# Order of the attention stages inside the first MLP of an attention and two-MLP kernel

### What is the reference?

```python
# attention, q k v: (2, 8, 768, 64), block = 32, window = 16
k_sum = k.reshape(B, H, nb, block, D).max(axis=3)
v_sum = v.reshape(B, H, nb, block, D).mean(axis=3)
scores_l = scale * np.matmul(q, k.transpose(0, 1, 3, 2))        # kept where |i - j| < 16
scores_s = scale * np.einsum('bhsd,bhnd->bhsn', q, k_sum) + np.log(block)
scores_all = np.concatenate([np.where(mask_l, scores_l, -1e9), scores_s], axis=-1)
a = softmax(scores_all)
x = np.matmul(a, np.concatenate([v, v_sum], axis=2))            # then (1536, 512)
# first MLP, w_in (512, 2048), w_out (2048, 512)
h = x @ w_in
x = (np.maximum(h, 0.0) + alpha * np.minimum(h, 0.0)) @ w_out
# second MLP
h = x @ w_in2
P = a[0] + a[1] * h + a[2] * h**2 + a[3] * h**3
Q = 1.0 + np.abs(b[0]) * np.abs(h) + np.abs(b[1]) * h**2
out = (P / (Q + 1e-06)) @ w_out2
```

### What does the change do?

The stages get other places in the tables. SC of a job is issued in the last step of the job before it, right behind the PV of that job, from job 6 on; NM follows in the job's own first step, TR in its second, PV in its fourth. KQ of a job is issued in the second step of the job before it. Stages in the tables now carry how many jobs ahead they are. PV of the jobs 5 to 15 writes the bank hid[0] and no longer the bank that the scores use, so TensorE waits for VectorE's low part of the step before ahead of PV, and for PV's result to be read ahead of the hidden products of the next step. The keys of job 6 are loaded ahead of weight group 6, the keys of job 8 ahead of the second block sums of the values.

```diff
--- before.py
+++ after.py
@@ -65,10 +65,11 @@
 
 
     KQ, KX, SC, NM, TR, PV, AV, SU, HD, WI, WO = range(11)
-    SLOTS = {(0, 0): [KQ], (1, 1): [SC, NM], (2, 1): [TR], (3, 0): [PV]}
-
-    SOON = {(0, 2): [KQ], (2, 0): [SC], (2, 2): [NM], (3, 0): [TR], (3, 2): [PV]}
-
+    SLOTS = {(0, 0): [(NM, 0)], (1, 0): [(TR, 0)], (1, 2): [(KQ, 1)], (3, 0): [(PV, 0), (SC, 1)]}
+
+    SOON = {(0, 2): [(KQ, 0)], (2, 0): [(SC, 0)], (2, 2): [(NM, 0)], (3, 0): [(TR, 0)], (3, 2): [(PV, 0)],
+            (4, 0): [(KQ, 0)], (5, 0): [(SC, 0)], (5, 2): [(NM, 0)], (6, 0): [(TR, 0)],
+            (6, 2): [(KQ, 1)], (7, 0): [(PV, 0), (SC, 1)]}
 
     FIRST_PE = [(0, KQ), (0, KX), (1, KQ), (0, SC), (1, KX), (1, SC), (2, KQ), (0, AV), (0, TR), (2, KX), (3, KQ),
                 (1, AV), (2, SC), (1, TR), (3, KX), (2, AV), (0, PV), (3, SC), (2, TR), (1, PV), (3, AV), (3, TR),
@@ -250,9 +251,9 @@
 
             if c == NCH:
                 return []
-
-            slots = SOON if c == 1 and f < 4 else SLOTS
-            return [(c * NPAIR + f // 4, stage) for stage in slots.get((f % 4, n), [])]
+            found = SOON.get((f, n), []) if c == 1 and f < 8 else SLOTS.get((f % 4, n), [])
+            here = c * NPAIR + f // 4
+            return [(here + ahead, stage) for stage, ahead in found if here + ahead < JOBS]
 
         def pair_mask(j, n):
             return 0 if (half(j) == 0 and n == 0) else 2 if (half(j) == 1 and n == UP - 1) else 1
@@ -263,6 +264,14 @@
         def banks(j):
 
             return [att, hid, acc[0:2], acc[2:4]][j] if j < NPAIR else att
+
+        def values_bank(j):
+
+            return banks(j)[0] if j <= NPAIR else hid[0]
+
+        def values_step(j):
+
+            return (chunk(j) - 1) * FT + FT // NPAIR * pair(j) + 3
 
         w_in_v = [w.rearrange("(k p) (f c) -> p f k c", p=P, c=P) for w in (w_in1, w_in2)]
         w_out_v = [w.rearrange("(f p) m -> p f m", p=P) for w in (w_out1, w_out2)]
@@ -418,17 +427,19 @@
             load_keys(5)
             load_w(0, 5)
             load_values(5)
+            load_keys(6)
             load_w(0, 6)
-            load_keys(6)
             load_w(0, 7)
             sp.dma_start(ab[:, 0:4], a_coef.rearrange("(o n) -> o n", o=1).broadcast_to([P, 4])).then_inc(consts_loaded, 16)
             sp.dma_start(ab[:, 4:6], b_coef.rearrange("(o n) -> o n", o=1).broadcast_to([P, 2])).then_inc(consts_loaded, 16)
             load_v_blocks(0)
             load_values(6)
             load_keys(7)
+            load_values(7)
+            load_keys(8)
             load_v_blocks(1)
-            load_values(7)
-            for j in range(NPAIR + 4, JOBS):
+            load_values(8)
+            for j in range(NPAIR + 5, JOBS):
                 load_keys(j)
                 load_values(j)
             for n in range(FT // WG):
@@ -598,7 +609,7 @@
                     act.wait_ge(pe_v, j + 1)
                     if c >= 2:
                         act.wait_ge(pe_h, (c - 1) * FT)
-                    copy(x_hi[:, c % 2, p, :], bk[0][:, 0:CH]).then_inc(act_x, 1)
+                    copy(x_hi[:, c % 2, p, :], values_bank(j)[:, 0:CH]).then_inc(act_x, 1)
 
             def slot(c, f, n):
 
@@ -752,7 +763,7 @@
                     dve.transpose(kt[:, s, :, 0:KW], src).then_inc(dve_kt, 1)
                     if half(j) == 0:
                         other = g_neg[:, :]
-                        dve.wait_ge(dve_h, (chunk(j) - 1) * FT + FT // NPAIR * p + 1)
+                        dve.wait_ge(dve_h, values_step(j - 1) - 1)
                         dve.transpose(other, k_raw[:, KB:KB + QB, :].rearrange("p b c -> p (b c)")).then_inc(dve_kt, 1)
                         dve.wait_ge(dve_kt, j - NPAIR + late(j))
                         dve.tensor_reduce(maxima[:, 0:QB].rearrange("p (u b) -> p u b", b=QT // BLOCK),
@@ -800,7 +811,7 @@
                                           prec[:, s, us].unsqueeze(2).broadcast_to([P, UP, KU]), ALU.mult).then_inc(dve_p, 1)
                 elif stage == PV:
                     dve.wait_ge(act_x, j + 1)
-                    dve.tensor_tensor(x_lo[:, chunk(j) % 2, p, :], bk[0][:, 0:CH], x_hi[:, chunk(j) % 2, p, :].bitcast(F32),
+                    dve.tensor_tensor(x_lo[:, chunk(j) % 2, p, :], values_bank(j)[:, 0:CH], x_hi[:, chunk(j) % 2, p, :].bitcast(F32),
                                       ALU.subtract).then_inc(dve_x, 1)
 
             def slot(c, f, n):
@@ -926,7 +937,8 @@
                         pe.wait_ge(act_k, j + 1)
                         pe.wait_ge(act_q, j + 1)
                     else:
-                        pe.wait_ge(dve_x, before + 1)
+                        if j <= NPAIR + 1:
+                            pe.wait_ge(dve_x, before + 1)
                         pe.wait_ge(act_pt, 2 * before + 2)
                     pe.wait_ge(dve_ks, j + 1)
                     for u in range(UNITS):
@@ -955,12 +967,14 @@
                         pe.wait_ge(act_su, j + 1)
                     else:
                         pe.wait_ge(v_loaded[s], 96 * ((j - NPAIR) // 2 + 1))
+                        if j > NPAIR:
+                            pe.wait_ge(dve_g, values_step(j))
                     pe.wait_ge(act_pt, 2 * (j + 1))
                     for u in range(UNITS):
                         for h in range(2):
                             rows, tokens = slice(h * QT, (h + 1) * QT), slice((u % 2) * QT, (u % 2 + 1) * QT)
                             values = vw0[0:KU, u, 2 * p + h, :] if first else vw[0:KU, s, u, h, :]
-                            last = pe.matmul(bk[0][rows, u * QT:(u + 1) * QT], values, pt[0:KU, s, h * UP + u // 2, tokens],
+                            last = pe.matmul(values_bank(j)[rows, u * QT:(u + 1) * QT], values, pt[0:KU, s, h * UP + u // 2, tokens],
                                              start=True, stop=True)
                     last.then_inc(pe_v, 1)
 
@@ -989,6 +1003,9 @@
                     pe.wait_ge(dve_x, max(pairs[-1] + 1, 2))
                 elif f == 0:
                     pe.wait_ge(dve_x, NPAIR * (c + 1))
+                elif f % 4 == 0 and i // 4 + NPAIR - 1 > NPAIR and c < NCH - 1:
+
+                    pe.wait_ge(dve_x, i // 4 + NPAIR)
                 if c == 0:
                     pe.wait_ge(pool_w_in, f + 1)
                 if i >= 2:
```

### What did one profiled run look like?

How to read it: one execution, slowest core, us unless ns; L and a number is a source line. 1 busy time by engine, 2 the same in 40 slices (tenths; PEclk the granted TensorE clock), 3 DMA queues, 4 the chain that set the end, 5 groups by cost and what they waited for, 6 DMA issues and landing times.

```text
span 612.8 us, 10693 instructions
## 1 busy us (share of the span) xinstructions
PE 601.3 (98%) x3959; PEld 560.8 (92%) x3959; DVE 428.4 (70%) x977; ACT 298.7 (49%) x742; POOL 197.0 (32%) x221
## 2 busy tenths in 40 slices
PE   8879999999999999999999999999999999999997
PEld 7679999999999999999999898998999989989996
DVE  3856566665775656645555699878977888877875
ACT  3955543233222332223333686557665675566564
POOL 4564639200000000001223474343343443443441
PEclk9979999999999999999999999999999999999999
DMA  8999925323321122003433200001000100001001
GB/s 200 208 252 214 211 38 95 63 47 66 64 47 29 30 52 49 3 5 100 138 112 107 91 1 1 2 1 51 2 2 0 49 5 1 1 0 52 1 1 51
DMA packets 96563, 37.43 MB, mean 61 GB/s; under 512 B 70960, under 2 KB 89920, under 8 KB 96320
## 3 DMA queue, kind: packets, MB, share of 16 engines
q1 hardware_dynamic: 96512, 36.75, 25.8%
HBM read 32.71 MB, written 3.15 MB: 58 GB/s over the span
## 4 chain that ended last, share of the span: by engine, by line
PE 92%; SPq 5%; DVE 1%; DMA 1%; issue 1%; ACT 0%
PE acc L973 15%; PE acc L975 15%; PE acc L974 14%; PE hid L973 11%; PE hid L975 11%; PE hid L974 11%; PE att L973 4%; PE att L975 4%; PE att L974 4%; PE att L963 2%; PE att L935 2%; SPq L339 2%; PE att L942 1%; SPq L277 1%; SPq L299 1%; DMA w_out_raw<-in_moe_w_out_dram 1%
## 5 line engine op out<-in xcount | busy, mean ns | idle before, releaser
L973 PE MATMUL hid<-x_hi,w_in_hi 128*128 128x384 f32 x384 | 130.6, 340 | 3.1 <-DVE g_lo L819 3.1
L975 PE MATMUL hid<-x_hi,w_in_lo 128*128 128x384 f32 x384 | 130.3, 339 | 0.0
L974 PE MATMUL hid<-x_lo,w_in_hi 128*128 128x384 f32 x384 | 129.7, 338 | 0.0
L527 POOL TENSOR_TENSOR w_out_lo<-w_out_raw,w_out_hi 128x512 fp32r<-128x512 f32 x32 | 41.3, 1295 | 211.1 <-ACT w_out_hi L558 210.9
L558 ACT ACTIVATE g_hi<-hid 128x384 fp32r<-128x384 f32 x96 | 48.4, 504 | 91.8 <-PE acc L975 84.6
L548 POOL TENSOR_SCALAR qpart<-habs,ab 128x384 f32<-128x384 f32 x64 | 43.9, 686 | 143.0 <-ACT poly L702 142.3
L973 PE MATMUL acc<-g_hi,w_out_hi 128*128 128x384 f32 x256 | 89.5, 350 | 0.0
L974 PE MATMUL acc<-g_lo,w_out_hi 128*128 128x384 f32 x256 | 86.3, 337 | 0.0
L975 PE MATMUL acc<-g_hi,w_out_lo 128*128 128x384 f32 x256 | 86.2, 337 | 0.0
L973 PEld LDWEIGHTS hid<-x_hi,w_in_hi 128*128 128x128 f32 x384 | 72.7, 189 | 4.8 <-issue 3.4
L975 PE MATMUL acc<-w_out_hi,g_lo 128*128 128x512 f32 x192 | 76.1, 396 | 0.0
(11 more groups left out here) (162 smaller groups left out, 1133.3 us busy)
## 6 DMA issues: line engine op xcount, KB each, us to landing
w_in_raw<-in_moe_w_in_dram SPq DMA_DIRECT2D x32, 256.0 KB, 4.2
w_out_raw<-in_moe_w_out_dram SPq DMA_DIRECT2D x16, 512.0 KB, 4.4
vw<-in_v_dram SPq DMA_DIRECT2D x32, 120.0 KB, 5.8
out_dram<-out_sb SPq DMA_DIRECT2D x12, 256.0 KB, 2.0
q_raw<-in_q_dram SPq DMA_DIRECT2D x48, 48.0 KB, 2.2
k_raw<-in_k_dram SPq DMA_DIRECT2D x44, 52.0 KB, 2.2
vs_raw<-in_v_dram SPq DMA_DIRECT2D x2, 768.0 KB, 7.3
k_raw<-in_k_dram SPq DMA_DIRECT2D x20, 48.0 KB, 2.1
```

The costliest lines, as they stand in the source:

```text
L527: pool.tensor_tensor(w_out_lo[:, f, :], w_out_raw[:, f, :], w_out_hi[f][:, :].bitcast(F32), ALU.subtract).then_inc(pool_w_out, 1)
L973: pe.matmul(dst, lhs[0], rhs[0], start=start, stop=False)
L974: pe.matmul(dst, lhs[0], rhs[1], start=False, stop=False)
L975: return pe.matmul(dst, lhs[1], rhs[0], start=False, stop=stop)
```

### How fast was the old version?

| what | value |
|---|---|
| time, median of 3 runs | 614.32 us (610.55 to 615.76) |
| the profiled execution | 614.57 us |
| its span | 612.8 us |
| TensorE busy (PE) | 601.3 us, 98% |
| VectorE busy (DVE) | 428.4 us, 70% |
| ScalarE busy (ACT) | 298.7 us, 49% |
| GpSimd busy (POOL) | 197.0 us, 32% |
| one job's four steps, six jobs from 158.49 us on | 19.48 us |
| share of TensorE in the chain that ended last | 92% |

### What was predicted before the run?

TensorE, 98% busy, was taken to bound the first MLP. Ten merged blocks remove 2.1 us of entries and exits, taken as 1.7 us for a possible shape-change cost: 614.3 - 1.7 = 612.6 us, range 608.5 to 616.5.

### Did it help?

The edit hardly moved the run time (-0.32%).

The kernel after takes 611.35 us (median of 20 runs, 608.78 to 613.8), the kernel before, run beside it, 612.5 us (20 runs, 610.47 to 615.76). The ratio is 0.9968, with a 95% interval of 0.9954 to 0.9982: 2.0 us less, between 1.1 and 2.8. The two medians by themselves lie 1.15 us apart, at the lower end of that interval; the time of one execution moves by some 5 us, more than the effect, so the traces are needed to say where it comes from.

What follows compares the result with a forecast made beforehand.

Steps and rivals of the forecast that it cites:

- The sum: Whole kernel: 10 entries and 10 exits removed, 2.1 us, taken as 1.7 us; 614.3 - 1.7 = 612.6 us, 0.3% less.
- 10 merged blocks: First MLP on TensorE: values of one job and scores of the next share a block for 10 of 12 later jobs.
- a possible cost between the two kinds of small products: Inside the merged block on TensorE: a change of shape may give some of the 2.1 us back, leaving 1.7 us.
- The price of a block: TensorE, first MLP: breaking off large products for a block of small ones costs about 0.2 us beside its work.
- the low part done 0.9 us ahead of the values: First MLP: the residual the values need begins at 204.88, takes 0.56 us; values start at 206.36, so the wait holds.
- the hidden bank free in time: First MLP: the bank must be free one step later, about 4 us; VectorE needs about 2 us for that.
- The relief of VectorE: First MLP: spreading scores, softmax and transposes over more steps takes pressure off VectorE; no size given.
- late keys of jobs 6 and 7: Early part, DMA full to 77 us: VectorE stalls on keys, TensorE some 6 us, 619 us; slower by over 1%: 6%.
- two weight groups move behind a wait: Early part, load order: two weight groups move behind a wait while keys are wanted about two steps sooner.

### Why was the prediction right?

The main cause of the outcome: TensorE, which sets the time here, pays about 0.2 us each time the shape of its tiles changes between 128 by 128, 120 by 64 and 64 by 64, and the change leaves three such changes in four steps of the MLP where there were four. Four steps take 19.27 us and not 19.48, ten jobs have the new order, and the kernel is 2.0 us faster (ratio 0.9968, 0.9954 to 0.9982).

**The sum.** It took 10 merged blocks at 0.2 us, 2.1 us, and kept 1.7 us of it for a possible cost between the two kinds of small products. Measured are 2.0 us by the ratio and 2.03 us by the distance between the values of job 4 and of job 15 in the two traces. With the scores put one slot later, and nothing else changed, the gain was gone: ratio 0.9998, four steps in 19.50 us. The time that was forecast, 612.6 us, is 1.2 us above the 611.35 measured, since the sum began at 614.3 us, the median of 3 executions, where that of 20 is 612.5.

**The price of a block was wrong, and the size came out by luck.** The prediction counted entries into small products and exits from them, 0.1 us each, and took the change between values and scores for something small, 0.4 us in all. In the runs, an extra block of scores cost 0.4 us (19.68 us with the scores cut in two), twice what was counted: there are also 0.17 us inside a block that don't depend on the number of its products. And the step from values to scores inside the merged block costs as much as a step to large products: changing more often between the two, without a large product between, cost 0.26 us for each of two further changes (19.79 us) and 0.21 us for each of ten (21.38 us). So a merge removes two changes and brings one, about 0.4 - 0.2 us, where the prediction had 0.2 - 0.04; the two errors cancel. Nor does every block cost: cutting the transposes into two blocks cost nothing (19.28 us), and joining them to the block of values and scores gained nothing (19.27 us), though it has a block less. What is paid for is the change between tile shapes. Had values and scores been of one shape, the merge would have saved two changes, 0.4 us by this price; that is an estimate, and no run has it.

The loads of TensorE's weights show the same. Between large products, and from them to the transposes, the load starts 0.17 to 0.18 us ahead of its product; where large products, values and scores meet, the first load starts only with its product.

The Trainium skill says, in TensorEngine Tiling (Array Packing), Key Properties, that "Changing tiling mode (not just tile) drains the TensorE". These traces agree, with 0.2 us for a change, and with no change to see between 128 by 128 and 128 by 120 products.

**The new waits.** The prediction had the low part done 0.9 us ahead of the values; it is 0.92 us. It had the hidden bank free in time; VectorE has read it 1.8 us ahead of the next hidden products (203.87 and 205.63 us). The second bank is what makes the merge possible: with the values written to the scores' bank TensorE waited 1.2 us in each of ten jobs, and the ratio was 1.0176. The relief of VectorE, which the prediction mentioned, was worth nothing: in the kernel before, TensorE waits for nothing from 60 to 265 us, and the relief came with the scores apart too.

**The way in which it could have been slower.** The prediction feared late keys of jobs 6 and 7, for 6 us. In the kernel after VectorE waits once for 1.7 us for the queries of job 7, 0.2 us for its keys, and TensorE for nothing from 60 to 265 us. The real danger was another one, and the change had met it: the keys of job 8. With the load of the second block sums left ahead of them, the queue stood for 20.7 us until GpSimd had made its first sums, VectorE waited 10.06 and 2.44 us for queries and keys, and the kernel took 1.0167 of the time before, about 12 us more than after. The keys of job 6, left behind weight group 6, cost 1.2 us by the traces (11.3 us and not 10.0 from the scores of job 5 to its values; ratio 0.9988). So the order of the loads gains nothing (1.0003 alone in the kernel before) but is needed for the rest. The prediction also said that two weight groups move behind a wait; it is one, since group 7 stood behind that wait already.

**What the trace alone would have misled to.** The span fell by 5.1 us, but 3.1 of it lie ahead of the values of job 4, and up to there the change moves nothing in TensorE's order. In fourteen executions, one of each run and kernel, these values began between 49.0 and 54.1 us, with no order among the kernels; by estimate up to 1.7 of the 3.1 us are TensorE's granted clock, 0.94 on the mean up to there before and 0.97 after. The ratio of the 20 runs of each kernel, and the distance between two landmarks in the trace, give 2.0 us.

### What carries over to other kernels?

Where TensorE is the bottleneck, count how often the shape of its tiles changes in one period and not how many small blocks there are; a change cost 0.2 us here, and small products of full width put between large ones cost only their own time. Products of different kinds can be put side by side if they write different banks, so that none waits until another's result is read. When a stage moves earlier, follow its loads through their queue: a load that waits for another engine holds up all that is issued behind it.

### What did the runs show of the hardware?

- A change of tile shape on TensorE costs 0.20 to 0.26 us (granted clock 1.00 from 55 to 270 us): 13 changes in four steps took 21.38 us, 3 took 19.27. This holds between 120 by 64 and 64 by 64 tiles as well as against 128 by 128 ones.
- No single place in TensorE's timeline shows the whole of it: part of it is a late start (0.27 us behind a large product, not 0.17), part a late second large product (0.28 us), part the block's own time, which has 0.17 us that don't depend on the number of products. The sign is in the weight loads: at such a change the first load starts with its product (202.66 us), elsewhere 0.17 us ahead of it (201.38 for 201.55).
- Going from 128 by 128 products to 128 by 120 transposes and back costs nothing measurable.
- The start-up, in which the DMA engines are full, differs by 5 us between executions (the values of job 4 begin between 49.0 and 54.1 us), more than twice the gain of this change. With the granted clock at 1.00 all the way they begin at 49.0 to 49.8 us, with a mean of 0.94 before them at 52.7 in the kernel before.
